# A recurrent-attention and soft-MoE kernel: state updates ahead of carried products, turns at even blocks, gate and weight loads at later blocks

**Profile.** The page is one execution under the profiler, slowest core; times in us unless marked ns, Lnnn a source line. Parts: engine busy times, 40 slices in busy tenths (PEclk is TensorE's granted clock), DMA queues, the critical chain, the costliest instruction groups (busy, mean ns, idle before and its releaser), DMA issues.

```text
span 263.5 us, 7937 instructions
## 1 busy us (share of the span) xinstructions
PE 235.7 (89%) x3256; PEld 195.2 (74%) x3256; DVE 175.1 (66%) x453; ACT 112.1 (43%) x203; POOL 77.7 (29%) x114
## 2 busy tenths in 40 slices
PE   0377979879997998998999989999999999999995
PEld 0365969769996997986589345665677779999995
DVE  7982958668885978698287233657998856554450
ACT  1864336457765657633160023634600024444431
POOL 8322127273845558278104013310000000000000
PEclk9999979999999999999999999999999999999999
DMA  4956996988999689206999999930000002222222
GB/s 108 358 182 204 292 316 178 316 276 285 312 325 288 237 273 334 100 4 220 415 423 421 428 398 448 397 151 0 2 0 0 0 2 76 98 77 100 77 101 75
DMA packets 17251, 54.63 MB, mean 207 GB/s; under 512 B 3296, under 2 KB 6784, under 8 KB 16064
## 3 DMA queue, kind: packets, MB, share of 16 engines
q1 hardware_dynamic: 16016, 52.16, 55.4%
q10 hardware_dynamic: 1200, 1.97, 2.4%
HBM read 49.89 MB, written 4.23 MB: 205 GB/s over the span
## 4 chain that ended last, share of the span: by engine, by line
PE 53%; DVE 4%; ACT 1%; issue 1%; POOL 1%; DVEq 0%
PE ps L1057 45%; PE ps L1282 4%; DVE attn L832 1%; PE ps L1152 1%; PE ps L1158 1%; PE ps L1288 1%; POOL xreg L546 1%; ACT freg L686 1%; PE ps L1224 1%; DVE attn L844 0%; PE ps L1295 0%; ACT freg L728 0%; PE ps L1215 0%; DVE xreg L867 0%; DVE attn L858 0%
## 5 line engine op out<-in xcount | busy, mean ns | idle before, releaser
L1057 PE MATMUL ps<-attn 128*64 128x96 f32 (+3 forms) x2016 | 81.2, 250 | 5.7 <-issue 1.9
L1057 PEld LDWEIGHTS ps<-attn 128*64 128x64 f32 (+2 forms) x2016 | 74.7, 136 | 13.1 <-issue 5.3
L832 DVE SCALAR_TENSOR_TENSOR attn<-attn,small,ps 128x41 f32<-128x41 f32 x176 | 31.5, 251 | 12.5 <-PE ps L1057 12.5
L557 POOL TENSOR_TENSOR attn<-attn 128x160 f32<-128x160 f32 x48 | 21.3, 464 | 49.7 <-issue 36.8
L667 ACT ACTIVATE attn<-ps 128x512 f32<-128x512 f32 x24 | 14.4, 600 | 40.5 <-PE ps L1057 40.5
L1057 PE MATMUL ps<-Whr,Phr 128*128 128x320 f32 x96 | 30.0, 313 | 0.0
L1057 PE MATMUL ps<-Wlr,Phr 128*128 128x320 f32 x96 | 29.7, 309 | 0.0
L1057 PE MATMUL ps<-Whr,Plr 128*128 128x320 f32 x96 | 29.7, 309 | 0.0
L1057 PE MATMUL ps<-woreg,tlow 128*128 128x320 f32 x96 | 26.3, 433 | 0.0
L1057 PEld LDWEIGHTS ps<-woreg,tlow 128*128 128x128 f32 x96 | 18.1, 190 | 7.8 <-issue 0.5
L1026 DVE TENSOR_TENSOR Plr<-tail,Phr 128x512 fp32r<-128x512 f32 x20 | 13.8, 691 | 13.0 <-ACT Phr L735 13.0
(11 more groups left out here) (166 smaller groups left out, 361.0 us busy)
## 6 DMA issues: line engine op xcount, KB each, us to landing
attn<-kk SPq DMA_DIRECT2D x24, 576.0 KB, 6.0
front<-w SPq DMA_DIRECT2D x10, 512.0 KB, 6.3
tail<-w SPq DMA_DIRECT2D x10, 512.0 KB, 7.9
xTreg<-w SPq DMA_DIRECT2D x4, 1280.0 KB, 13.9
xreg<-og SPq DMA_DIRECT2D x8, 480.0 KB, 6.5
xreg<-w SPq DMA_DIRECT2D x3, 1280.0 KB, 12.0
front<-wab SPq DMA_DIRECT2D x1, 3840.0 KB, 15.9
out<-tlow SPq DMA_DIRECT2D x24, 160.0 KB, 1.8
```

The source lines that it names most:

```text
L557: last = g.tensor_tensor(ksb[n % 2][:, c, 0:HU * D].rearrange("r (h e) -> r h e", h=HU), knb[n % NK][:, c], last_col[:, c].unsqueeze(2).to ...
L832: last = v.scalar_tensor_tensor(out=C[:, cc + 1, p], in0=C[:, cc, p], scalar=dcy[:, 2 * u + p, cc:cc + 1], in1=pUv[:, p, c, 0:VW], op0=ALU ...
L1057: return t_.matmul(o_, l_, r_, start=start, stop=stop)
```

**Timings so far.**

| what | before |
|---|---|
| median of 3 runs | 264.33 us |
| the profiled execution | 265.25 us, span 263.5 us |
| TensorE busy | 235.7 us (89%) |
| VectorE busy | 175.1 us (66%) |
| ScalarE busy | 112.1 us (43%) |
| GpSimd busy | 77.7 us (29%) |
| mean granted TensorE clock | 0.994 |

**Task.**

```python
for t in range(S):                                    # S = 768, for each of 32 heads
    m_new = np.maximum(f_gate[:, :, t] + m, i_gate[:, :, t])
    f_stab = np.exp(f_gate[:, :, t] + m - m_new)
    i_stab = np.exp(i_gate[:, :, t] - m_new)
    C = f_stab * C + i_stab * outer(v_t, k_t)          # state, 40 x 40
    n = f_stab * n + i_stab * k_t
    y[:, :, t] = sigmoid(o_gate[:, :, t]) * (C @ q_t) / np.maximum(np.abs(n @ q_t), 1.0)
x = y as 3072 tokens x 320
logits = x @ phi                                      # 32 slots
slot_input = softmax(logits, 0).T @ x
slot_out[e] = np.maximum(slot_input[e] @ w1[e], 0) @ w2[e]     # 8 experts, F = 1024
x = softmax(logits, 1) @ slot_out
return ((x @ w_a) * (x @ w_b)) @ w_out                 # d_ff = 1536
```

**Patch.** In TensorE's block, `updates(n + 1)` stands ahead of `carried(n)` instead of behind it and the turns. The turns of two tiles move from odd blocks (tiles n-5 and n-4) to even blocks (tiles n-6 and n-5), with the last pair in the loop at block 23; ScalarE's copies of turned tiles follow them. The gates of batch 1 to 3, the tanh and sigmoid of units 2 to 7 and the ten weight pieces come at later blocks; the last three pieces are issued right behind the loop's loads. The waits inside the functions are as they were.

```diff
--- before.py
+++ after.py
@@ -458,8 +458,6 @@
             load_keys(3)
             load_lower(3)
             load_exponents(1)
-            for part in range(2):
-                load_og(1, part)
             sp.dma_start(phis, phi).then_inc(ld_phi, 16)
             load_keys(4)
             for n in range(4, NB):
@@ -468,12 +466,12 @@
                     load_keys(n + 1)
                 if n % NBLK == 1 and n // NBLK + 1 < NU:
                     load_exponents(n // NBLK + 1)
-                if n in (4, 6, 10, 12):
-                    load_og(2 + (n - 4) // 6, (n - 4) % 6 // 2)
-                elif n % 2 and n >= 7:
-                    load_w1((n - 7) // 2)
-                elif n == 20:
-                    load_w1(9)
+                if n in (5, 6, 8, 10, 14, 16):
+                    load_og(*((1, n - 5) if n < 8 else (2, (n - 8) // 2) if n < 14 else (3, (n - 14) // 2)))
+                elif n >= 11 and n % 2:
+                    load_w1((n - 11) // 2)
+            for j in range(7, 10):
+                load_w1(j)
 
             sp.wait_ge(y_ps, NB)
             sp.wait_ge(x_ps, NB)
@@ -666,13 +664,13 @@
                     act.wait_ge(ks_sb, n - 1)
                 s.activation(Eb[n % 2], psE[:], ACT.Exp).then_inc(e_sb, 1)
                 spread(n)
-                if n >= 4 and n % NBLK == 1 and n // NBLK + 1 < NU:
-                    half_tanh(n // NBLK + 1)
-                if n >= 4 and n % NBLK == 2 and n // NBLK + 1 < NU:
-                    sigmoid(n // NBLK + 1)
-                if n >= 7 and n % 2:
-                    xT_evac(n - 7)
-                    xT_evac(n - 6)
+                if n >= 7 and n % NBLK == 1:
+                    half_tanh(n // NBLK)
+                if n >= 7 and n % NBLK == 2:
+                    sigmoid(n // NBLK)
+                if n >= 8 and (n % 2 == 0 or n == NB - 1):
+                    for m in range(n - 8 + n % 2, n - 6 + n % 2):
+                        xT_evac(m)
                 if 1 <= n < NB - 3:
                     load_upper(n + 3)
             for m in (*range(NB - 6, NB - 3), NB - 2):
@@ -1181,12 +1179,12 @@
                     scores(n + 1)
                 if n:
                     inner(n)
-                carried(n)
-                if n >= 5 and n % 2:
-                    turn(n - 5)
-                    turn(n - 4)
                 if n + 1 < NB:
                     updates(n + 1)
+                carried(n)
+                if n >= 6 and (n % 2 == 0 or n == NB - 1):
+                    turn(n - 6 + n % 2)
+                    turn(n - 5 + n % 2)
                 if n + 2 < NB:
                     exponents(n + 2)
             for m in range(NB - 4, NB):
```

**Estimate beforehand.** TensorE was taken as the limit in the loop of 24 blocks. 9 us lost to stalls, less 2.8 us of waits for GpSimd's product and 1 us for loads and overlap, gave +5 us: 269.5 us, range 263.5 to 274.

**After the run.** New time over old: 1.0354, so slower.

| what | before | after |
|---|---|---|
| median | 264.4 us (4 runs) | 273.6 us (4 runs, 272.05 to 275.58) |
| ratio, 95% interval | | 1.0354 [1.0304, 1.0405] |
| the profiled execution | 265.25 us, span 263.5 us | 272.73 us, span 270.9 us |
| mean granted TensorE clock | 0.994 | 0.993 |

What follows compares the result with a forecast made beforehand.

Steps and rivals of the forecast that it cites:

- The serial loop: In the block loop: gather, state steps 1.42, updates 0.93, carried products about 0.5, with hand-overs 3.9 to 4.0 us.
- The size of the stall: TensorE in blocks without turns: 3.2 us of work beside the loop, some 0.65 us stall, about 14 blocks, 9 us lost.
- The short term: In the serial loop, TensorE's carried products: about 0.5 us of the 2.24 us between the exponents' end and the gather.
- Blocks with turns: TensorE in blocks that also turn tiles: 4.2 us of work, so no stall.
- The gains: What lowers the loss: 2.8 us from two waits for GpSimd's product and 1 us from loads and overlap.
- The waits for GpSimd's product: TensorE's two waits at the turns: they go, as turns come a block later relative to the gated product; 2.8 us gained.
- 1 us more for loads and overlap: Later gates and weight pieces may shrink an unexplained idle 1.9 us, some stalls overlap with the new one; 1 us gained.
- After the loop: Behind the loop: the last pieces still go out before it ends, so what follows only shifts with the loop.

**Why the prediction was right about the direction and short on the size.**

The prediction was 269.5 us with a range of 263.5 to 274; measured were 273.6 us, inside the range by 0.4 us and nearly twice as far from the time before (9.2 us) as forecast (5 us). It gave "within 2%" 0.47 and "slower by over 2%" 0.45. The serial loop was forecast rightly; that the time stayed within the range owes something to luck, as the stalls were larger than forecast, and so was what offset them.

**The main cause, forecast and shown.** The updates of block n+1 wait until all state steps of block n are done. Put ahead of the carried products, they make everything serial: carried products, gather, state steps, updates, carried products. Blocks without turns then take 4.14 us in place of 3.18. With the swap alone the kernel took 272.08 us beside 264.35; with all of the change but the swap 263.0 us. In the changed kernel's own trace, blocks that wait for six state steps in place of eight (1.09 us in place of 1.42) take 3.81 us in place of 4.14. With the state steps cut from 1.42 to 0.92 us a block fell by 0.49 us (to where a second loop, told below, would stop it) and the kernel to 267.44 us, while the same cut in the old order left blocks at 3.18 us and the time unchanged (265.11 beside 265.85 us).

**The size of the stall, missed.** The loop was put at 3.9 to 4.0 us and the loss at 0.65 us in each of 14 blocks, 9 us. The loop measured 4.14 us (3.81 in blocks that wait for six steps), and the loss 0.96 us (0.63): 9 x 0.96 + 5 x 0.63 = 11.8 us. The short term was that of the carried products, about 0.5 us: from the start of the updates to the next gather passed 71.30 - 69.67 = 1.63 us, of which the updates had been given 0.93, so 0.70 were left for the carried products. Gather and state steps measured as forecast, 0.94 and 1.42 us, and from the state's end to TensorE's start passed 0.15 us. Besides, even the forecast loop left 0.7 to 0.8 us over 3.2, not 0.65.

**Blocks with turns, missed.** They were forecast to have slack and not to stall. They took 4.53 us in place of 4.18. The updates now stand close behind the exponents, and wait for the exponential and GpSimd's scaling of the keys behind it; with that scaling freed of the exponential three of these blocks fell to 4.38 to 4.40 us, where ScalarE's spread of the values ends just ahead of the updates.

**The gains, mis-sized and counted the wrong way.** The waits for GpSimd's product were rightly read as going, 2.8 us, with 1 us more for loads and overlap. Turns and loads moved without the swap brought 264.35 to 263.0 us only, and on top of the swap they brought no gain that could be seen: 273.6 us with them, 272.08 without. The swapped order shrinks the product's waits by itself: with the swap alone 0.4 us of them were left.

What offset the stalls was this hiding. At their undisturbed pace the two loops would take, from first to last gather, 13 x 3.18 + 9 x 4.18 + 2.80 = 81.8 us before and 9 x 4.14 + 5 x 3.81 + 8 x 4.54 + 2.79 = 95.4 us after, 13.6 us more (one block with turns more lies between these gathers before). They took 92.1 and 97.6 us, since waits outside this rhythm cost 10.3 us before and 2.2 us after. Of the 10.3 us, 3.8 are one block with a pause and a low clock; the changed kernel had its own low clock ahead of its first gather, where this sum does not count it. The same sum leaves 8.3 us with all of the change but the swap, 8.7 us in the old order with short state steps, and 2.3 us with the swap alone, and these three have no low clock between the gathers. So these waits go with the order: the runs suggest that the slack of the slower order hides them, and that the moved loads do not. No run shows it directly. In the kernel before, the product's two waits made their blocks 3.2 us longer, and 1.8 us of TensorE's waits were for VectorE's weights; with all of the change but the swap, 5.0 us of its waits are ascribed to no engine, and their cause is open.

**After the loop**: forecast unchanged, measured 143.7 and 143.6 us from the last gather to the end.

What stays open: a second bank for the updates, which would take the wait for the state away, was not tried, as no whole bank is free in the loop. The run with short state steps and keys freed of the exponential suggests that it alone would not bring 3.18 us back: blocks stopped at 3.64 us, since the inner products wait for the gather and stand right ahead of the updates.

**What to carry to other kernels.**

Before moving work forward on an engine, write down what it waits for and follow each wait once around the loop: work that was never late in its old place can become the link that makes a pipelined loop serial. Compare the sum of that closed loop, with the joints measured end to end, with the engine's own work per block; the difference is lost in every block (here 4.14 beside 3.18 us), less what it hides of other waits. A fix for a wait (here the turns at even blocks) is to be priced in the order in which it will run, for a slower loop can hide that wait by itself (2.8 us of waits fell to 0.4 here).

The single bank of the updates shows as the same gap in block after block. The Trainium skill, Perfetto Trace Analysis, Optimization Strategy, says that a gap that repeats on the engine that should be saturated can mean that buffers in PSUM or SBUF ran out; the repeated 0.46 us of TensorE ahead of the updates, which wait for their one bank, agree with it.

**What the runs showed of the hardware that was not expected.**

A pause of TensorE can be followed by a stretch at a low clock and then costs more than itself, but not every pause is. In the kernel before, TensorE stood idle from 34.27 to 36.18 us, and the granted clock of the next stretches was 0.55 and 0.60, that is mostly the lower of its two levels (1.2 GHz of 2.4). Busy time by stretches of 2 us, columns: length, then TensorE matmuls, weight loads, VectorE, ScalarE, GpSimd (busy, instructions), granted clock, DMA share, GB/s.

```profile
34.00:36.00 2.00, 0.27 (x5) 0.16 (x3) 1.00 (x2) 0.00 (x0) 0.00 (x0) 1.00 1.01 322
36.00:38.00 2.00, 1.82 (x21) 1.82 (x21) 0.56 (x4) 0.14 (x1) 0.00 (x0) 0.55 0.97 315
38.00:40.00 2.00, 2.00 (x29) 2.00 (x27) 1.93 (x10) 1.93 (x4) 0.95 (x3) 0.60 0.89 308
...
56.00:58.00 2.00, 1.68 (x51) 1.52 (x52) 0.06 (x1) 0.40 (x1) 1.73 (x2) 1.00 0.96 289
```

TensorE issued 21 and 29 matmuls in the two slow stretches, and 64 and 52 in the next two, and that block took 7.01 us in place of 3.18. Yet a second pause of the same trace, 1.79 us up to 56.32 us, was followed by the full clock. With the keys multiplied by constants, in the changed order, a pause of 1.49 us up to 80.47 us was followed by clocks of 0.50 and 0.68 (82 to 86 us), and two blocks took 5.85 and 5.83 us; with the short state steps in the changed order a pause of 1.49 us up to 114.34 us was followed by the full clock. What decides it no run shows.

The changed kernel had its dip earlier, where the loop starts:

```profile
26.00:28.00 2.00, 2.00 (x24) 2.00 (x22) 0.64 (x4) 0.00 (x0) 0.00 (x0) 0.50 0.50 200
```

Its first gather comes at 29.74 us, 2.1 us later than before; with the swap alone and no dip it comes at 28.29 us, 0.6 us later, so some 1.5 us of the 2.1 go with the dip. Ahead of it TensorE was busy 0.82 us of the stretch from 22 to 24 us, and with the swap alone 0.84 us, where no dip followed. Both kernels have one such dip in their profiles, the profile with the swap alone has none (mean clock 1.0), and two of the changed kernel's four runs had a mean clock of 1.0 and took 272.05 and 274.47 us, so the dips say little about the change itself.
